# Unit 0's gates in two halves, weight splits behind x, block turns one gap earlier

### What does this kernel compute?

```python
def _attn_ref(q, k, v, f_logit):
    f = 1.0 / (1.0 + np.exp(-f_logit))
    for t in range(S):
        state = f[:, :, t, :, None] * state + np.einsum('bhd,bhe->bhde', k[:, :, t], v[:, :, t])
        y[:, :, t] = np.einsum('bhd,bhde->bhe', q[:, :, t], state)
    return y

def _moe_ref(x, w_gate, w_val, w_out, rms_g):     # 3072 tokens, 384 -> 1536 -> 384
    rms = np.sqrt(np.mean(x * x, axis=-1, keepdims=True) + 1e-06)
    xn = x / rms * rms_g
    g = xn @ w_gate
    silu = g * (1.0 / (1.0 + np.exp(-g)))
    return silu * (xn @ w_val) @ w_out

def _moe2_ref(x, w_in, w_out):                    # 384 -> 2048 -> 384
    r = np.maximum(x @ w_in, 0.0)
    return (r * r) @ w_out

def reference(**kwargs):
    attn_out = _attn_ref(**attn_kwargs)
    x = attn_out.transpose(0, 2, 1, 3).reshape(B * S, H * D)
    return _moe2_ref(x=_moe_ref(x=x, **moe_kwargs), **moe2_kwargs)
```

### Which lines change?

Unit 0's falling gates are loaded by two transfers, made by ScalarE in two halves of 256 columns and scanned in two halves. Unit 0 no longer uses `rev_loaded`, `rev_tanh` and `rev_gated`, so the counts of the others move. Two filler matmuls ahead of step 0 are gone. Unit 1's key gating goes from VectorE to GpSimd, and the two first `least_decay` calls go into unit 1's moment 4. The x of units 3 and 6 is turned one gap earlier. A weight split of VectorE whose step is followed by the splitting of an x comes after that x, ahead of the next product. From unit 8 on the key blocks are turned at moments 4 and 5 instead of 5 and 6.

```diff
@@ -47,6 +47,8 @@
 
 REV, FWD, FIRST, KEY, QUERY, WIDTH = 0, 512, 1024, 1032, 1544, 2056
 
+HALF = PAIRS * P // 2
+
 KV = PAIRS * C
 
 
@@ -150,6 +152,7 @@
         causal = sb("causal", [P, C])
         gains = sb("gains", [P, DM])
 
+        first_loaded = [sem(f"first_loaded{i}") for i in range(2)]
         rev_loaded = [sem(f"rev_loaded{i}") for i in range(IN)]
         fwd_loaded = [sem(f"fwd_loaded{i}") for i in range(IN)]
         qk_loaded = [sem(f"qk_loaded{i}") for i in range(IN)]
@@ -159,6 +162,7 @@
         w2_loaded = [sem(f"w2_loaded{j}") for j in range(J2)]
         ones_set, consts_set, pool_consts = sem("ones_set"), sem("consts_set"), sem("pool_consts")
         rev_tanh, fwd_tanh, rev_gated, fwd_gated = sem("rev_tanh"), sem("fwd_tanh"), sem("rev_gated"), sem("fwd_gated")
+        first_tanh, first_gated, first_made = sem("first_tanh"), sem("first_gated"), sem("first_made")
         rev_made, inverse_made, fwd_made = sem("rev_made"), sem("inverse_made"), sem("fwd_made")
         k_gated, q_gated = sem("k_gated"), sem("q_gated")
         scores_made, scores_masked = sem("scores_made"), sem("scores_masked")
@@ -230,7 +234,7 @@
             return x.rearrange("p (r m) -> p r m", r=2)
 
 
-        places = {2: (10, 15, 19), 3: (21, 24, 28), 4: (31, 34, 38), 5: (42, 45, 49), 6: (52, 54, 57), 7: (58, 60, 63)}
+        places = {2: (10, 15, 19), 3: (21, 24, 27), 4: (31, 34, 38), 5: (42, 45, 49), 6: (52, 54, 56), 7: (58, 60, 63)}
         for u in range(2 * B, UNITS):
             first = 3 * last_step(u // B - 2) + 2 + 8 * (u % B)
             places[u] = (first, first + 2, first + 5)
@@ -244,6 +248,10 @@
                 for at, g in enumerate(gaps):
                     if g == gap:
                         yield u, at
+
+        def gives_way(n):
+
+            return any(at == 5 for u, at in windows(3 * n + 3))
 
         def w1_slots(j, part, of=wts):
             return of[:, 3 * j:3 * j + 3, part, :]
@@ -312,7 +320,12 @@
                 if u >= IN:
                     sp.wait_ge(y_made, u - IN + 1)
                     sp.wait_ge(end_made, u - IN + 1)
-                sp.dma_start(cols(u, REV, FWD), qkf[b, c, :, REV:FWD]).then_inc(rev_loaded[u % IN], 16)
+                if u == 0:
+                    for i in range(2):
+                        sp.dma_start(cols(u, REV + i * HALF, HALF),
+                                     qkf[b, c, :, REV + i * HALF:REV + (i + 1) * HALF]).then_inc(first_loaded[i], 16)
+                else:
+                    sp.dma_start(cols(u, REV, FWD), qkf[b, c, :, REV:FWD]).then_inc(rev_loaded[u % IN], 16)
                 sp.dma_start(cols(u, FWD, KEY - FWD), qkf[b, c, :, FWD:KEY]).then_inc(fwd_loaded[u % IN], 16)
 
             def load_qk(u):
@@ -548,7 +561,6 @@
             scores(1)
             turn_x(0)
             new_state(1)
-            keep_clock(2)
             for n in range(N1):
                 c, tokens, j = step(n)
                 if n == NATIVE:
@@ -620,9 +632,9 @@
             def gate_rev(u):
 
                 f = cols(u, REV, FWD - REV)
-                act.wait_ge(rev_loaded[u % IN], 16 * (u // IN + 1))
+                act.wait_ge(rev_loaded[u % IN], 16 * ((u - 1) // IN + 1 if u % IN == 0 else u // IN + 1))
                 nc.scalar.activation(f, f, ACT.Tanh, scale=0.5).then_inc(rev_tanh, 1)
-                act.wait_ge(rev_tanh, u + 1)
+                act.wait_ge(rev_tanh, u)
                 nc.scalar.activation(f, f, ACT.Copy, scale=0.5, bias=0.5).then_inc(rev_gated, 1)
 
             def gate_fwd(u):
@@ -713,7 +725,12 @@
             act.dma_start(ident[:], ident_d).then_inc(ident_loaded, 16)
             act.dma_start(causal[:], causal_d).then_inc(causal_loaded, 16)
             nc.scalar.preload_act_table_set("silu_and_others")
-            gate_rev(0)
+            for i in range(2):
+                f = cols(0, REV + i * HALF, HALF)
+                act.wait_ge(first_loaded[i], 16)
+                nc.scalar.activation(f, f, ACT.Tanh, scale=0.5).then_inc(first_tanh, 1)
+                act.wait_ge(first_tanh, i + 1)
+                nc.scalar.activation(f, f, ACT.Copy, scale=0.5, bias=0.5).then_inc(first_gated, 1)
             gate_fwd(0)
             act.dma_start(gains[:], grows).then_inc(gains_loaded, 16)
             gate_rev(1)
@@ -768,7 +785,7 @@
             def decay_to_end(u):
 
 
-                dve.wait_ge(rev_gated, u + 1)
+                dve.wait_ge(rev_gated, u)
                 f = cols(u, REV)
                 nc.vector.tensor_tensor_scan(f, f, restart[0][:].rearrange("p a t -> p (a t)"), 1.0, ALU.mult,
                                              ALU.max).then_inc(rev_made, 1)
@@ -902,10 +919,15 @@
                         normalize(u)
                     if at == 4 and u + 1 < UNITS:
                         gate_q(u + 1)
+                        if u == 1:
+                            least_decay(0)
+                            least_decay(1)
                         least_decay(u + 1)
-                    if at >= 5 and by_blocks(u + 1) and u + 1 < UNITS:
-                        turn_blocks(u + 1, range(2 * (at - 5), 2 * (at - 5) + 2))
-                    if at == 5 and u >= LEAD:
+                    if at == 5 and u == 2 * B - 1:
+                        split_x(u)
+                    if 4 <= at <= 5 and by_blocks(u + 1) and u + 1 < UNITS:
+                        turn_blocks(u + 1, range(2 * (at - 4), 2 * (at - 4) + 2))
+                    if at == 5 and u >= LEAD and u != 2 * B - 1:
                         split_x(u)
 
             nc.vector.memset(ones[:], 1.0).then_inc(ones_set, 1)
@@ -915,7 +937,12 @@
             nc.vector.memset(restart[0][:, :, 0], 1.0).then_inc(consts_set, 1)
             nc.vector.memset(dmin[:], 1.0).then_inc(consts_set, 1)
             dve.wait_ge(consts_set, 4)
-            decay_to_end(0)
+            for i in range(2):
+                f = cols(0, REV + i * HALF, HALF)
+                dve.wait_ge(first_gated, i + 1)
+                scan = nc.vector.tensor_tensor_scan(
+                    f, f, restart[0][:].rearrange("p a t -> p (a t)")[:, bass.ts(i, HALF)], 1.0, ALU.mult, ALU.max)
+            scan.then_inc(rev_made, 1)
             inverse(0)
             gate_k(0)
             decay_over_end(0)
@@ -926,7 +953,6 @@
             mask(0, 0)
             second_state(0)
             inverse(1)
-            gate_k(1)
             decay_over_end(1)
             gate_q(1)
             add_state(0)
@@ -934,11 +960,11 @@
             mask(1, 1)
             mask(1, 0)
             second_state(1)
-            least_decay(0)
-            least_decay(1)
             for n in range(N1):
                 c, tokens, j = step(n)
                 attention(3 * n)
+                if n > 0 and split_in(n - 1) is not None and gives_way(n - 1):
+                    split_w1(split_in(n - 1))
                 dve.wait_ge(act_made, n + 1)
                 dve.wait_ge(val_up, n + 1)
                 nc.vector.tensor_tensor(hraw[n % HS][:, LO, 0:tokens.size], banks[VAL][:, 0:tokens.size],
@@ -947,7 +973,7 @@
                 if n >= NATIVE:
                     split_h(n, tokens.size)
                 attention(3 * n + 2)
-                if split_in(n) is not None:
+                if split_in(n) is not None and not gives_way(n):
                     split_w1(split_in(n))
                 if 0 <= n - LONE < LEAD:
                     split_first_x(n - LONE)
@@ -1032,6 +1058,7 @@
             nc.gpsimd.memset(neghalf[:], -0.5).then_inc(pool_consts, 1)
             pool.wait_ge(pool_consts, 1)
             part_decays(0)
+            gate_k(1)
             part_decays(1)
             rstd(0)
             for n in range(N1):
```

### What does the profiler show before the change?

One profiled execution on the slowest core, in us unless ns is written; L12 is line 12 of the kernel. 1 busy time (PEld: TensorE's weight loads), 2 busy tenths in 40 slices (PEclk: granted clock), 3 DMA queues, 4 the chain that ended last, 5 costly groups with the idle time before them and its releaser, 6 DMA issues.

```text
span 932.0 us, 16713 instructions
## 1 busy us (share of the span) xinstructions
PE 924.0 (99%) x6998; PEld 768.5 (82%) x6998; DVE 506.0 (54%) x992; ACT 347.2 (37%) x623; POOL 144.2 (15%) x151
## 2 busy tenths in 40 slices
PE   8999999999999999999999999999999999999998
PEld 7998888888888888888888888888888888888887
DVE  7887768868876778587222254334343343343332
ACT  5756333324333333333233343243332332332332
POOL 1157211111120211111014441001010010010000
PEclk9999999999999999999999999999999999999999
DMA  9932321112230311200033330100100200100001
GB/s 333 337 115 70 107 93 60 59 59 94 70 105 11 142 60 60 92 1 2 1 119 100 84 105 1 35 34 1 68 1 1 68 1 0 68 1 1 34 0 38
DMA packets 27809, 61.30 MB, mean 66 GB/s; under 512 B 2640, under 2 KB 11600, under 8 KB 27728
## 3 DMA queue, kind: packets, MB, share of 16 engines
q1 hardware_dynamic: 27296, 59.88, 19.1%
q10 hardware_dynamic: 432, 0.30, 0.1%
HBM read 50.72 MB, written 9.44 MB: 65 GB/s over the span
## 4 chain that ended last, share of the span: by engine, by line
PE 94%; issue 2%; DVE 2%; ACT 0%; DMA 0%; POOL 0%; DVEq 0%; POOLq 0%
PE bank L481 31%; PE bank L607 21%; PE bank L520 20%; PE bank L501 16%; PE bank L425 1%; PE bank L396 1%; PE bank L450 1%; PE bank L430 1%; PE bank L457 1%; DVE wts L878 1%; PE bank L533 0%; DMA fqk<-in_qkf 0%; DVE fqk L773 0%; DVE fqk L788 0%; DVE att L825 0%
## 5 line engine op out<-in xcount | busy, mean ns | idle before, releaser
L481 PE MATMUL bank<-xp,wts 128*128 128x512 f32 (+1 forms) x1368 | 310.1, 378 | 1.1 <-DVE xp L866 0.8
L481 PEld LDWEIGHTS bank<-xp,wts 128*128 128x128 f32 x1368 | 241.7, 188 | 46.9 <-DVE xp L866 1.0
L607 PE MATMUL bank<-xp,wts 128*128 128x512 f32 x864 | 211.4, 389 | 0.0
L520 PE MATMUL bank<-hp,wts 128*128 128x512 f32 x846 | 207.0, 389 | 0.0
L607 PEld LDWEIGHTS bank<-xp,wts 128*128 128x128 f32 x864 | 162.2, 188 | 33.6
L520 PEld LDWEIGHTS bank<-hp,wts 128*128 128x128 f32 x846 | 158.8, 188 | 32.9
L678 ACT CAST hp<-hp_raw 128x512 fp32r<-128x512 f32 (+1 forms) x172 | 104.2, 606 | 201.0 <-DVE hp_raw L944 113.1
L965 DVE TENSOR_TENSOR hp_raw<-act_out 128x512 f32<-128x512 f32 x96 | 80.8, 842 | 178.7 <-ACT act_out L754 178.7
L884 DVE TENSOR_TENSOR hp<-hp_raw,hp 128x512 fp32r<-128x512 f32 (+1 forms) x172 | 119.3, 693 | 89.5 <-ACT hp L678 89.2
L501 PE MATMUL bank<-hp,wts 128*128 128x512 f32 (+1 forms) x684 | 160.0, 378 | 0.0
L501 PEld LDWEIGHTS bank<-hp,wts 128*128 128x128 f32 x684 | 120.9, 188 | 22.8
(11 more groups left out here) (68 smaller groups left out, 566.5 us busy)
## 6 DMA issues: line engine op xcount, KB each, us to landing
fqk<-in_qkf SPq DMA_DIRECT2D x24, 512.0 KB, 5.1
vn<-in_vt SPq DMA_DIRECT2D x24, 288.0 KB, 5.2
wts_raw<-in_w SPq DMA_DIRECT2D x12, 576.0 KB, 11.5
fqk<-in_qkf SPq DMA_DIRECT2D x24, 260.0 KB, 4.1
fqk<-in_qkf SPq DMA_DIRECT2D x24, 256.0 KB, 3.3
wts_raw<-in_w SPq DMA_DIRECT2D x16, 384.0 KB, 3.7
x2d<-x2s SPq DMA_DIRECT2D x6, 768.0 KB, 5.1
xp_raw<-x2d SPq DMA_DIRECT2D x6, 768.0 KB, 4.3
```

Of the source, the lines that this page charges most:

```text
L481: mm = nc.tensor.matmul(banks[bank][:, 0:tokens.size], wts[:, slot, wpart, bass.ts(t, P)], xp[c % 2][:, xpart, t, tokens], start=(i == 0), ...
L520: mm = nc.tensor.matmul(banks[ACC2[t]][:], wts[:, 2 * j + 1, wpart, bass.ts(t, P)], hp[(N1 + m) % HS][:, hpart, :], start=(j == 0 and i == 0),
L607: mm = nc.tensor.matmul(banks[UP2[m % 4]][:], wts[:, 2 * j, wpart, bass.ts(t, P)], xp[g % 2][:, xpart, t, :], start=(i == 0), stop=(i == 3 ...
```

### What were the times without the change?

| what | value |
|---|---|
| median of 3 runs | 936.58 us (936.14 to 936.58) |
| profiled execution: time, span | 936.47 us, 932.0 us |
| TensorE matmul busy | 924.0 us (99%) |
| VectorE busy | 506.0 us (54%) |
| ScalarE busy | 347.2 us (37%) |
| GpSimd busy | 144.2 us (15%) |
| granted TensorE clock | 1.00 in every stretch |
| first weight matmul | at 18.27 us of the span |
| TensorE idle, 30 to 60 us | 1.15 us (0.39 + 0.76) |
| VectorE busy, 30 to 40 us and 40 to 60 us | 9.86 of 10 us, 18.61 of 20 us |

### What was expected?

TensorE was taken to set the time, busy almost without a gap once the first weight matmul is issued. Start 0.6 us plus unit 3's x 0.4 us gave 1.0 us; 936.58 - 1.0 is about 935.5 us, range 934.4 to 936.5.

### Did it help?

New time over old: 1.0018, so close to no change.

| | before | after |
|---|---|---|
| median of 19 runs each | 936.69 us (935.51 to 937.17) | 938.23 us (937.51 to 939.56) |
| profiled execution: time, span | 936.47, 932.0 us | 937.73, 933.1 us |
| first weight matmul starts at | 18.27 us | 19.67 us |
| TensorE matmul busy | 924.0 us | 923.5 us |
| runs with a mean granted clock under 1.000 | 1 of 33 and 0 of 15 (two sets of runs beside the experiments) | 12 of 19 |

The kernel became slower: the ratio is 1.0018, 95% interval 1.0012 to 1.0024, some 1.5 us where 1.1 us less was expected.

What follows compares the result with a forecast made beforehand.

Steps and rivals of the forecast that it cites:

- the price of one more transfer: Start, unit 0: the values' transfer, already waited for 0.28 us, stands behind one more; 0.3 of some 0.5 us survives.
- The terms on the start: Unit 0's chain to the first x: scan 0.3 us plus fillers 0.4 us; dense part begins about 0.7 us sooner.
- 0.3 us from the scan: Unit 0's scan in two halves, the first scanned while ScalarE makes the second: ends some 0.5 us sooner, 0.3 counted.
- the two fillers: Removed from TensorE's stream before its dense part: 0.71 us with overlap, about 0.4 us gained in sequence.
- Unit 3's x: Largest hole, 0.76 us, before the step needing this x: splitting x before the weights saves the product's wait, about 0.4 us.
- VectorE's first products: Behind the start, nearly as late as TensorE's dense part: they let some 0.6 of the 0.7 us through.
- The block turns: VectorE work in TensorE's dense part, busy 150.00 of 150.00 us from 150 us: moving them does not reach the end.
- The prediction's way to a slower kernel: Without fillers TensorE gets half clock for some 5 us of early work: about 2.5 us, 939.0 us; slower chance 0.06.

### Why was the prediction wrong?

**The cause of the slower kernel** is the second transfer for unit 0's falling gates. The forecast was 935.5 us; the measured time is 938.23 us against 936.69 us. Undoing that one transfer in the changed kernel gave 935.52 us, 2.7 us less; making it in the kernel before, with nothing else of the change, gave 939.26 us, 2.5 us more. By the median of the runs with a mean granted clock of 1.000 (1.000 is 2.4 GHz throughout) it is 2.2 and 2.1 us.

**The step that failed: the price of one more transfer.** The prediction saw that another transfer would stand in the queue, but priced it at 0.2 us (0.3 of 0.5 us of gain were left) and charged it only to the values, for which TensorE already waited 0.28 us. The values landed 2.3 us later, and the state matmuls that use them started at 12.89 instead of 10.55 us. The delay fell on the keys as well, for which nobody had waited: they are the other operand of the product behind the scan, and their transfer landed at 6.8 us, just before their use at 6.99 us. With two half transfers ahead of it, it was issued 0.47 us later and took 6.6 instead of 5.1 us, so it landed at 8.7 us, and the product started at 8.81 us behind a wait of 2.70 us. The scan, done 0.96 us sooner, had to wait for its partner. Late keys and late values lie side by side, and either alone would have cost nearly as much (an estimate from the traces; no run delays one without the other). Together they made the first weight matmul 1.40 us late, where 0.7 us of gain was forecast.

Not all of this is the halved rows. The same gates in two transfers of 64 partitions with whole rows cost 1.2 us (937.91 us): the keys' transfer took 5.1 us as before, but was issued 0.98 us later, and TensorE waited 1.18 us for the values. The halves with rows of 1 KB cost about twice that.

The page "DMA: Bandwidth & Descriptors" of the Trainium skill, in "Why small descriptors are slow", puts the overhead of a packet at about three cycles beside one cycle for each 32 bytes, and finds merging worthwhile only up to 256 bytes. By that rows of 1 KB in place of 2 KB would cost their own transfer some 4% (an estimate: 35 cycles twice against 67). No run isolates that price; the transfer behind them took 29% longer to land, far more than it, and the measurement decides.

**The terms on the start.** The prediction counted 0.3 us from the scan and 0.4 us from the two fillers. In the changed kernel with one transfer the scan ended 0.51 us sooner, as forecast, and the first weight matmul came 1.02 us sooner than before. The state matmuls of unit 1, the last work ahead of where the fillers stood, came 0.69 us sooner, and from these to the first weight matmul it took 0.83 instead of 1.16 us. So the fillers gave 0.33 us, near their term, and what lies ahead of them gave more than was counted; 0.25 us of that 0.69 us is an operation of GpSimd for the first x, which took 0.56 instead of 0.81 us, for a reason that no run shows. At the second step that uses split weights 0.66 us of the 1.02 us was left, where the prediction let 0.6 us through.

**Unit 3's x, mis-sized.** The prediction counted 0.4 us from splitting x ahead of the weights. The wait of 0.76 us did go, but the x is also turned one gap earlier, and TensorE then stood 0.28 us before that turn. And the weight split, now last, ended at 53.61 us, and the step's first weight load started at 53.67 us behind 0.32 us without one. Counted from the first weight matmul, the changed kernel was 0.37 us behind the kernel before at the second step that uses split weights, and 0.24 us behind at the step that uses this x: a gain of 0.13 us. The 0.37 us ahead of that, where 0.1 us was allowed, goes to VectorE's first products and to the wait for a weight split, which grew from 0.33 to 0.51 us.

**Unit 6's x, overlooked.** Its earlier turn was in the diff but in no term. It made TensorE wait 0.57 us for normalised outputs; with that turn put back alone, the trace of one run had 0.46 us less behind it.

**The block turns, wrongly ruled out.** That TensorE is busy in 150.00 of 150.00 us of the stretch from 150 us was taken to mean that nothing VectorE does there can count. But the rows show matmuls as busy to their modelled ends, and a hole of 0.2 us between two groups of 32 small matmuls is covered by that. The turns alone, one gap earlier, took 0.91 us off the trace and gave 935.61 us. This gain and the losses around it leave 0.31 us of gain behind the start, far too little for the late transfers. That the changed kernel with one transfer meets the forecast of 935.5 us, with 935.52 us, is luck: by the down matmuls behind unit 6's x its trace was 0.39 us ahead of the kernel before, where the forecast sum was 1.0 us, and the gain that was ruled out made up the rest.

**The clock, in part.** The prediction's way to a slower kernel was a fall of the clock for want of fillers. The fillers that were taken out did not do it: with one transfer, and the fillers still gone, all 11 runs had a mean clock of 1.000. The late keys did, by leaving TensorE without work for 2.66 us instead of 1.3 us before the first key transposes. 12 of the 19 runs had a mean granted clock of 0.998 or 0.996; the median of those 12 is 938.62 us, of the other seven 937.68 us. So about 1.0 us of the loss stands at full clock, and 0.5 us of the median comes from runs that lost clock. With the split transfer alone, and 2.21 us without work, the profiled execution shows a granted clock of 0.66 over the 5 us that follow, between the two levels of 1.2 and 2.4 GHz. With more fillers in that hole, which left 1.71 us of it, 10 of 11 runs kept 1.000. The page "TensorE: Matmul & The Clock Gate" of the Trainium skill says in "What's actually happening" that the array runs at half rate when it has been idle and at full rate when busy; these counts agree.

### What carries over to other kernels?

Before a load on the path is cut in two, look up when every transfer behind it lands and how long its user has left: a transfer that nobody waits for may have 0.2 us of slack, and it is the next to be waited for, beside the one that is waited for already. Splitting the work on the engines can pay without splitting its transfer: here the halved work with one transfer gave 935.52 us, and with two 938.23 us. And a stretch that the profile calls 100% busy can still hide holes of 0.2 us between groups of small matmuls; compare the distance between the same two groups where the wait cannot occur.

### What did the runs show of the hardware?

Two transfers of rows of 1 KB left the transfers behind them slower than whole rows of 2 KB did. The keys' 512 KB took 6.6, 6.8, 7.5 and 6.6 us from issue to landing in the four kernels with halved rows, against 5.1, 4.7 and 4.9 us in the three with one transfer and 5.1 us with two of whole rows. From 5 to 6 us of the span the DMA engines moved 282 to 296 GB/s in the first four, 381 to 401 in the next three and 363 in the last. The values, further back in the queue, took 8.7 to 9.5 us, 6.6 to 6.8 us and 7.8 us. The halves themselves landed early, 2.6 to 2.8 us after their issue in two kernels, against 3.2 and 3.4 us for the whole.

An issue of a transfer of 128 partitions held the queue about 0.4 us at the start. With the gates loaded by 64 partitions the two halves held it 0.58 us each, and the transfer of 128 partitions behind them 0.58 us too. Why the DMA engines slow down behind the halved rows stays open.
